# The rows sorted by expert stay in SBUF, transposed, instead of being written to DRAM and read back for each slot

### What does this kernel compute?

```python
def _moe_ref(x, expert_emb, tau, w1, w2):            # x: 3072 x 384, w1: 8 x 384 x 1024, w2: 8 x 1024 x 384
    ...
    logits = xn @ en.T / tau
    expert_idx = np.argmax(logits, axis=1)
    ...
    for e in range(E):
        mask = expert_idx == e
        ...
        h = np.maximum(x[mask] @ w1[e], 0.0)
        out[mask] = gate_w[mask, None] * (h @ w2[e])

def _moe2_ref(x, w1, w2, w3, w_out):
    a = x @ w1
    b = x @ w2
    h = a * b @ w3
    return (h @ w_out).astype(np.float32)
```

### What does the change do?

The attention's rows now pass through a ring of four tiles in SBUF and live in DRAM in the order of the original rows (`rec_dram`). The scatter to `x_sorted` is gone, and so are the loads of each slot and of the gate column. Instead a second, full list is made by TensorE: 24 matmuls of a one-hot matrix against 120 columns (24 windows of 128 places, times tile number, lane number and the gate in three bf16 parts). GpSimd gathers the rows of 512 places at a time with this list. TensorE turns six such batches, ScalarE and VectorE copy them to `xT` in SBUF, and each slot splits its 432 columns from there. The batches 1 to 5 are turned in slots 0 to 4 after the fourth part of the first layer (`TURN_AT`), where before each slot turned the rows of the next one. In slots 0 to 4 the split of the first rows of `mT` is left out; `sem_inc` stands in for it.

```diff
+BATCH = 4
+BATCHES = NT // BATCH
+TURN_AT = 3
+LISTS = 5
...
-    marks = early("marks", [P, SUB + 1])
...
+    gathering = ExitStack()
+    xs = gathering.enter_context(nc.sbuf_tensor("xs", [P, BATCH, DM], F32))
...
-    xs = keep("xs", [P, SUB * PITCH + 40])[:, 0:SUB * PITCH].rearrange("p (i r) -> p i r", r=PITCH)
...
+        def store_x(c, b):
+            sp.wait_ge(x_done, c * B + (b + 1))
+            sp.dma_start(rec_dram[b, run_of(c, 1)].rearrange("a p n -> p (a n)"), x_ring[:, b, :]
+                         ).then_inc(x_stored[b], 16)
...
-        def load_x(t, taken):
-            off = sp.value_load(t_off[0:1, bass.ds(t, 1)], min_val=0, max_val=NTOK)
-            need(sp, turned, taken)
-            sp.dma_start(xs[:, :, 0:ROW], xs_dram[bass.ds(off, SUB * P), :].rearrange("(i p) r -> p i r", p=P)
-                         ).then_inc(xs_landed, 16)
...
-        sp.wait_ge(zero_out, 16 * SUB)
-        sp.wait_ge(scattered, 16 * NT)
+        sp.wait_ge(gathered, 16 * BATCH)
         for c in range(CHUNKS):
             load_piece(e, c, (c + 1) * KF // CHUNKS)
-            if c == 0:
-                load_x(1, KD)
-        sp.dma_start(gi[:], xs_dram[0:NTOK, DM:ROW].rearrange("(i p) r -> p i r", p=P)).then_inc(gi_landed, 16)
...
-                if c == CHUNKS - 1:
-                    load_x(t + 2, t * KD + 2 * KD)
                 load_piece(e, c, t * KF + (KF + (c + 1) * KF // CHUNKS))
...
...
-        pool.wait_ge(pos_done, 1)
+        def gather(w):
+            pool.indirect_dma_start(
+                out=xs[:, w % BATCH, :], out_offset=None, in_=rec_dram.rearrange("b c p n -> (b c p) n"),
+                in_offset=bass.IndirectOffsetOnAxis(ap=ids[:, w:w + 1].bitcast(U32), axis=0)
+                ).then_inc(gathered, 16)
...
         pool.wait_ge(x_done, NT)
-        def scatter(i):
-            pool.indirect_dma_start(
-                out=xs_dram, out_offset=bass.IndirectOffsetOnAxis(ap=pos[:, i:i + 1].bitcast(U32), axis=0),
-                in_=x_rows[:, i * ROW:(i + 1) * ROW], in_offset=None).then_inc(scattered, 16)
...
-            scatter(i)
-        pool.wait_ge(x_stored, 16 * NT)
+        pool.memset(xT[:, KD * NTOK:KD * NTOK + SW], 0.0).then_inc(xT_pad, 1)
+        for r in range(RING):
+            pool.wait_ge(x_stored[r], 16 * (NT // RING))
         pool.wait_ge(ids_done, 1)
-        for k in range(SUB):
-            gather(k)
-        for i in range(6, NT):
-            scatter(i)
-        pool.wait_ge(scattered, 16 * NT)
+        for w in range(BATCH):
+            gather(w)
         pool.wait_ge(w34_lo_done, KF)
         pool.memset(mT[:, :, 0:GRP], 0.0).then_inc(m0_zero, 1)
+        pool.wait_ge(ids_done, 2)
+        for w in range(BATCH, NT):
+            if w % BATCH == 0:
+                pool.wait_ge(turned, KD * (w // BATCH))
+            gather(w)
 
...
-        def turn(t):
-            if isinstance(t, int) and t == 0:
-                pe.wait_ge(xs0_landed, 16 * SUB)
-            else:
-                pe.wait_ge(xs_landed, t * 16)
+        def list_all():
+            pe.wait_ge(full_in, 1)
+            for i in range(NT):
+                mm = pe.matmul(b_y[:, 0:LISTS * NT], hot[:, i, :], full_pairs[:, i].rearrange("p v w -> p (v w)"),
+                               start=(i == 0), stop=(i == NT - 1))
+            mm.then_inc(full_done, 1)
+        def turn(b):
+            pe.wait_ge(gathered, b * (16 * BATCH) + 16 * BATCH)
+            need(pe, xT_act, b * 2)
+            need(pe, xT_dve, b)
             for k in range(KD):
-                for i in range(SUB):
+                for i in range(BATCH):
                     mm = pe.transpose(b_turn[k][:, i * P:(i + 1) * P], xs[:, i, k * P:(k + 1) * P], ident[:])
                 mm.then_inc(turned, 1)
 
                     need(pe, mT_act if k < 2 else mT_dve, t * 2 if k < 2 else t)
...
             first_layer(t, 0)
             for f in range(1, KF):
                 first_layer(t, f)
-                if f == KF - 1:
+                if turning and f == TURN_AT:
                     turn(t + 1)
                 second_layer(t, f - 1)
             second_layer(t, KF - 1)
 
         w34(5)
+        list_all()
         turn(0)
         w34(6)
         w34(7)
         pe.wait_ge(table_done, 1)
         slots = pe.value_load(t_count[0:1, 0:1], min_val=E, max_val=SLOTS)
         pe.wait_ge(w34_lo_done, KF - 2)
-        slot(0)
-        with pe.Fori(1, E) as t:
+        slot(0, True)
+        with pe.Fori(1, BATCHES - 1) as t:
+            slot(t, True)
+        with pe.Fori(BATCHES - 1, E) as t:
             slot(t)
         with pe.Fori(0, (SLOTS - E) // 2) as m:
             with pe.If(m * 2 + E < slots):
...
+                act.wait_ge(turned, k + 1)
                 act.copy(x_hi[:, k, 0:SW], b_turn[k][:, 0:SW]).then_inc(xh_done, 1)
+        def copy_xT(b):
+            for k in range(2):
+                act.wait_ge(turned, b * KD + (k + 1))
+                act.copy(xT[:, bass.ds(b * GRP + k * NTOK, GRP)], b_turn[k][:]).then_inc(xT_act, 1)
+        def split_x(t, off):
+            for k in range(KD):
+                act.copy(x_hi[:, k, 0:SW], xT[:, bass.ds(off + k * NTOK, SW)]).then_inc(xh_done, 1)
...
-                    if isinstance(t, int):
-                        act.wait_ge(m0_zero, 1)
-                    need(act, mT_act, t * 2)
-                    need(act, mT_dve, t)
+                if isinstance(t, int) and f == 1:
+                    copy_xT(0)
+                if turning and f == TURN_AT:
+                    copy_xT(t + 1)
+                if not turning and f == 1:
+                    act.wait_ge(mT_act, t * 2)
+                    act.wait_ge(mT_dve, t)
                     act.copy(m_hi[:], mT[:, :, 0:GRP]).then_inc(m0h_done, 1)
                 if f == KF - 1:
-                    split_x(t + 1)
-                for n in next_pieces(t, f):
+                    if turning:
+                        act.wait_ge(xT_dve, t + 2)
+                    split_x(t + 1, act.value_load(t_off[0:1, bass.ds(t + 1, 1)], min_val=0, max_val=NTOK))
...
-        slot(0)
-        with act.Fori(1, E) as t:
+        act.wait_ge(xT_pad, 1)
+        act.sem_inc(m0h_done, BATCHES - 1)
+        slot(0, True)
+        with act.Fori(1, BATCHES - 1) as t:
+            slot(t, True)
+        with act.Fori(BATCHES - 1, E) as t:
...
-        def take_rows(i):
+        def take_rows(i, r):
+            need(dve, nsq_done, i - RING + 1)
+            if not isinstance(i, int) or i >= RING:
+                dve.wait_ge(x_stored[r], (i - r) * 4)
             dve.wait_ge(xl_at, i + 1)
...
 
         low_w34(0)
         low_w34(1)
+        link(dve.tensor_tensor(in_window, window(NT), by_window(win, NT), ALU.is_equal))
+        low_w34(2)
         dve.wait_ge(list_done, 1)
         link(dve.tensor_reduce(rt[:, 416:416 + SUB], b_x[:, 32:32 + 2 * SUB].rearrange("p (h k) -> p k h", h=2), AXX,
                                ALU.add))
-        dve.tensor_copy(first_ids[:], rt[:, 416:416 + SUB]).then_inc(ids_done, 1)
+        dve.tensor_copy(ids[:, 0:SUB], rt[:, 416:416 + SUB]).then_inc(ids_done, 1)
+        low_w34(3)
+        dve.tensor_tensor(full_pairs[:, :, 0, :], in_window, by_window(tile_no[:], NT), ALU.mult)
+        link(dve.tensor_copy(parts[:, 0, :], gate))
+        link(dve.tensor_tensor(rest1, gate, parts[:, 0, :], ALU.subtract))
+        dve.tensor_scalar(full_pairs[:, :, 1, :], in_window, lane_no[:, 0:1], None, ALU.mult)
+        link(dve.tensor_copy(parts[:, 1, :], rest1))
+        link(dve.tensor_tensor(rest2, rest1, parts[:, 1, :], ALU.subtract))
+        dve.tensor_tensor(full_pairs[:, :, 2, :], in_window, by_window(parts[:, 0, :], NT), ALU.mult)
+        link(dve.tensor_copy(parts[:, 2, :], rest2))
+        dve.tensor_tensor(full_pairs[:, :, 3, :], in_window, by_window(parts[:, 1, :], NT), ALU.mult)
+        dve.tensor_tensor(full_pairs[:, :, 4, :], in_window, by_window(parts[:, 2, :], NT), ALU.mult).then_inc(full_in, 1)
...
+        def copy_xT(b):
+            dve.wait_ge(turned, b * KD + KD)
+            dve.tensor_copy(xT[:, bass.ds(b * GRP + 2 * NTOK, GRP)], b_turn[2][:]).then_inc(xT_dve, 1)
...
+        def split_x(t, off):
             for k in range(KD):
                 dve.wait_ge(xh_done, t * KD + (k + 1))
-                low(x_lo[:, k, 0:SW], b_turn[k][:, 0:SW], x_hi[:, k, 0:SW]).then_inc(xl_done, 1)
...
+                low(x_lo[:, k, 0:SW], xT[:, bass.ds(off + k * NTOK, SW)], x_hi[:, k, 0:SW]).then_inc(xl_done, 1)
+        low_w34(4)
+        dve.wait_ge(full_done, 1)
+        link(dve.tensor_reduce(rt[:, 416:416 + NT], b_y[:, 0:2 * NT].rearrange("p (v w) -> p w v", v=2), AXX, ALU.add))
+        dve.tensor_reduce(gate_sorted, b_y[:, 2 * NT:LISTS * NT].rearrange("p (v w) -> p w v", v=3), AXX, ALU.add)
+        link(dve.tensor_copy(ids[:, SUB:], rt[:, 416 + SUB:416 + NT]))
+        link(dve.tensor_tensor(g2[:], gate_sorted, gate_sorted, ALU.mult))
+        dve.sem_inc(ids_done, 1)
+        for f in range(KF // 2):
```

(211 more changed lines are left out.)

33 lines of the change are left out of this document (11 added, 22 removed).

### What does the profiler show before the change?

How to read it: one execution, slowest core, us unless ns; L and a number is a source line. 1 busy time by engine, 2 the same in 40 slices (tenths; PEclk the granted TensorE clock), 3 DMA queues, 4 the chain that set the end, 5 groups by cost and what they waited for, 6 DMA issues and landing times.

```text
span 731.6 us, 13675 instructions
## 1 busy us (share of the span) xinstructions
PE 722.7 (99%) x4859; PEld 647.7 (89%) x4859; DVE 329.0 (45%) x533; ACT 280.1 (38%) x518; POOL 203.1 (28%) x239
## 2 busy tenths in 40 slices
PE   7999999999999999999999999999999999999997
PEld 6999999966799999999999988988988989889887
DVE  6777776657447556455555541211212213113121
ACT  5666666434135535445354433212123022021130
POOL 5767666408710000000000002215024042041242
PEclk9999999999999999999999999999999999999999
DMA  7788885245478445254443550000000000010001
GB/s 220 203 255 241 264 250 143 67 132 183 150 240 230 117 141 172 86 153 127 132 148 92 167 146 29 1 11 32 1 22 22 0 32 11 0 43 0 17 27 43
DMA packets 81727, 79.52 MB, mean 109 GB/s; under 512 B 23880, under 2 KB 69960, under 8 KB 81696
## 3 DMA queue, kind: packets, MB, share of 16 engines
q1 hardware_dynamic: 78368, 68.88, 31.8%
q0 software_dynamic: 3328, 10.25, 3.8%
HBM read 64.09 MB, written 15.02 MB: 108 GB/s over the span
## 4 chain that ended last, share of the span: by engine, by line
PE 95%; DVE 2%; issue 1%; DMA 1%; ACT 0%; SPq 0%; POOLq 0%; POOL 0%; ACTq 0%; DVEq 0%
PE bank L797 14%; PE bank L799 14%; PE bank L798 14%; PE b_a L797 9%; PE b_a L798 9%; PE b_a L799 9%; PE b_a L655 4%; PE bank L664 3%; PE bank L704 3%; PE bank L684 3%; PE bank L695 3%; PE bank L731 3%; PE b_a L731 2%; PE bank L675 1%; PE bank L809 1%; PE bank L646 1%
## 5 line engine op out<-in xcount | busy, mean ns | idle before, releaser
L614 POOL TENSOR_TENSOR p_lo<-prod,p_hi 128x512 fp32r<-128x512 f32 x42 | 53.9, 1284 | 429.5 <-ACT p_hi L1056 429.5
L1053 ACT COPY a_sb<-b_a 128x512 f32<-128x512 f32 x48 | 28.3, 589 | 217.7 <-PE bank L799 217.7
L1385 DVE TENSOR_TENSOR prod<-bank,a_sb 128x512 f32<-128x512 f32 x48 | 33.2, 692 | 162.7 <-ACT a_sb L1053 162.7
L1015 ACT ACTIVATE h_hi<-b_a 128x432 fp32r<-128x432 f32 x64 | 34.1, 532 | 118.1 <-PE b_a L799 118.1
L1348 DVE SCALAR_TENSOR_TENSOR h_lo<-b_a,h_hi 128x432 fp32r<-128x432 f32 x64 | 38.9, 607 | 89.4 <-ACT h_hi L1015 89.4
L797 PE MATMUL bank<-h_hi,w_hi 128*128 128x432 f32 x192 | 70.1, 365 | 0.3 <-DVE h_lo L1348 0.3
L1276 DVE TENSOR_TENSOR w_lo<-w_raw,w_hi 128x768 fp32r<-128x768 f32 x72 | 67.4, 955 | 5.1 <-ACT w_hi L991 0.2
L797 PE MATMUL b_a<-x_hi,w_hi 128*128 128x432 f32 x192 | 69.0, 359 | 0.0
L799 PE MATMUL b_a<-x_hi,w_lo 128*128 128x432 f32 x192 | 68.8, 358 | 0.0
L798 PE MATMUL b_a<-x_lo,w_hi 128*128 128x432 f32 x192 | 68.7, 358 | 0.0
L799 PE MATMUL bank<-h_hi,w_lo 128*128 128x432 f32 x192 | 68.7, 358 | 0.0
(11 more groups left out here) (196 smaller groups left out, 1442.1 us busy)
## 6 DMA issues: line engine op xcount, KB each, us to landing
w_raw<-sets SPq DMA_DIRECT2D x80, 192.0 KB, 3.4
w_raw<-sets SPq DMA_DIRECT2D x40, 384.0 KB, 4.2
ring_all<-qkvf SPq DMA_DIRECT2D x24, 384.0 KB, 4.2
xs<-x_sorted SPq DMA_DIRECT2D x9, 772.0 KB, 6.2
ring_f<-qkvf SPq DMA_DIRECT2D x24, 192.0 KB, 4.1
ring_all<-qkvf SPq DMA_DIRECT2D x24, 192.0 KB, 3.4
x_recurrence<-x_all SPq DMA_DIRECT2D x24, 192.0 KB, 3.6
w_sb<-w_t SPq DMA_DIRECT2D x8, 512.0 KB, 4.7
```

The costliest lines, as they stand in the source:

```text
L614: pool.tensor_tensor(p_lo[:, f, :], prod[:, f % 2, :], p_hi[:, f, :].bitcast(F32), ALU.subtract).then_inc(pl_done, 1)
L1015: act.activation(h_hi[:, f % 2, 0:SW], b_h[f % 2][:, 0:SW], ACT.Relu).then_inc(hh_done, 1)
L1053: act.copy(a_sb[:, f % 2, :], b_a[f % 2][:]).then_inc(as_done, 1)
L1385: dve.tensor_tensor(prod[:, f % 2, :], b_b[f % 2][:], a_sb[:, f % 2, :], ALU.mult).then_inc(pr_done, 1)
```

### How long did it take before?

| | |
|---|---|
| time, median of 3 runs | 733.57 us (732.68 to 733.87) |
| profiled execution | 733.33 us, span 731.6 us |
| TensorE (PE) busy | 722.7 us, 99% of the span |
| VectorE / ScalarE / GpSimd busy | 329.0 / 280.1 / 203.1 us |
| TensorE's share of the chain that ended last | 95% |
| granted clock | 1.00 |
| transposes of sorted rows (L809) | 108 (9 turns of 12), 182.1 to 427.4 us |
| waits of TensorE, all together | 5.0 us: 4.5 us in the start of the attention, 0.3 us for `h_lo`, 0.2 us for the ranks |
| loads of sorted rows | 9 of 772 KB, median 6.2 us to landing |

### What did the forecast say?

TensorE, busy for 99% of the span, was taken as the bound: 3.9 us saved on turns and 1.3 us added for the list make minus 2.6 us; with 0.3 us allowed for waits, 731.3 us, range 729.8 to 733.8.

### Faster or slower?

Change in run time: +0.54%.

The changed kernel takes 737.25 us (median of 9 runs, 735.54 to 738.91), against 733.44 us before (10 runs): a ratio of 1.0054, 95% interval 1.0044 to 1.0065. It is slower by 0.5%, though the scatters and 8.7 MB of DMA traffic are gone (79.52 to 70.80 MB, HBM writes 15.02 to 9.49 MB). GpSimd is busy for 4.4 us less only (203.1 to 198.7), as it gathers all rows now. The profiled execution took 736.08 us, span 734.2.

What follows compares the result with a forecast made beforehand.

Steps and rivals of the forecast that it cites:

- The sum on TensorE's own work: On TensorE: 6 turns instead of 9 save 3.9 us, the full list adds 1.3 us; in sum minus 2.6 us.
- the 0.3 us that were allowed for new waits: Allowance of 0.3 us for batch 1's gathers before its turn and for the last ring tiles, whose stores are issued late.
- VectorE's longer chain: Before the table: five products of 576 elements, 0.77 us each, 5 to 6 us in all, ending near 178 us.
- The tightest place: Batch 1: gathers after the last w34 part and a memset land near 205 us; TensorE reaches the turn near 206.
- The rival that made the kernel slower: VectorE's chain delays last w34 part some 4 us, also memset and gathers; TensorE waits in slot 0; 736 us; slower 0.12.
- only TensorE's own work and new waits count: Whole kernel: TensorE is busy 99% of the span, so the scatters and loads that go away cost nothing now.

### Why was the prediction wrong?

The main cause is one more copy of the slot's code in TensorE's program. The change writes the loop over the slots as two, one that turns rows and one that doesn't. After them TensorE jumps over the never used code of extra slots to group 0, and that jump, free before, now costs 4.4 us of idle time and then 1.6 us at half clock. With the jump taken out of TensorE's program alone, the changed kernel took 731.1 us instead of 737.25. With the loop split in two and nothing else changed, the old kernel took 737.95 us instead of 733.19. Both are needed: the jump without the split cost the old kernel nothing (733.11 us without the jump, 733.38 with it), and the split without the jump left no gap.

- **The sum on TensorE's own work was nearly right.** Forecast: 3.9 us less for three turns, 1.3 us more for the full list. Measured: the stretch of the slots is 3.4 us shorter, the list took 1.26 us, so 2.1 us are saved where 2.6 were forecast. That the changed kernel without the jump takes 731.1 us, for a forecast of 731.3 with it, is partly luck: the 0.5 us that were forecast and not saved are made up by the 0.3 us that were allowed for new waits and did not come, and by an attention that ended 0.3 us earlier in that profile, for a reason that no run shows.
- **VectorE's longer chain was sized rightly.** The products of 576 elements took 0.75 us for 0.77 forecast, all inputs of the list were done at 175.7 us where 178 was forecast, and the last part of `w34` was split at 194.5 us, as before, still after 1.13 us of idle time.
- **The tightest place held.** The turn of the second batch of gathered rows, forecast at 206 us with its rows there at 205, began at 204.35 us without idle time; the last of its gathers was issued at 200.4. The rival that made the kernel slower, 736 us by a late `w34` part and late gathers, came near the measured time by a mechanism that didn't happen.
- **The failed step: "only TensorE's own work and new waits count", with waits looked for in data alone.** The forecast gave 0.3 us to new waits, all of them for data, and left out how the instructions reach TensorE. Measured: nothing for data, 4.4 us idle at the jump and 1.6 us by the lower clock behind it. The diff showed it: a second loop with a whole slot of 144 matmuls unrolled in it, ahead of a loop whose unused body is passed over four times. The trace before had a hint, a 16 KB instruction packet that ended at 430.47 us, 0.8 us before group 0 started. That the jump needed a fetch could be seen there; that the fetch would come too late could not.
- **How the stall is made up.** With the unused body cut to 12 transposes, idle time fell from 4.4 to 1.4 us and one of the two 16 KB packets went away, so 3.0 us hang on the length of the jump. With 12 idle transposes put back into slots 5 to 7, where the old kernel had its turns, it fell to 3.4 us, so the missing turns account for about 1.0 us. The old kernel with its loop split, which kept those turns, idles for 3.0 us, 1.3 us less. Lengthening the unused body by 12 transposes, to the length that it had before, changed nothing (4.5 us, 737.58 us).
- **The fetch is TensorE's, and the stall ends with it.** In all experiments only TensorE's program was edited. The packets of queue 8 in the span changed with it, those of queue 14, the other one with instructions, did not. In the kernels that stall, group 0 starts 0.0 to 0.6 us after a packet has ended (its start and the time it took, added up):

| kernel | packets of queue 8 / 14 | last packet before group 0 ended | group 0 started | idle before it |
|---|---|---|---|---|
| before | 17 / 14 | 430.47 | 431.23 | 0.04 |
| before, no jump | 16 / 14 | none from 425 us on | 432.06 | none |
| before, loop split in two | 18 / 14 | 433.71 | 434.03 | 3.04 |
| changed | 18 / 15 | 432.24 | 432.25 | 4.37 |
| changed, no jump | 17 / 15 | none from 425 us on | 428.65 | none |
| changed, 12 transposes more in the unused body | 19 / 15 | 432.31 | 432.53 | 4.54 |
| changed, 12 transposes more in slots 5 to 7 | 19 / 15 | 435.52 | 436.09 | 3.43 |
| changed, unused body of 12 transposes | 17 / 15 | 429.84 | 430.99 | 1.36 |

The Trainium skill, page "Runtime: NRT & Kernel Launch", section on instruction fetch mechanics, has a rule for this: code comes in pages of 16 KB, only the next page is fetched ahead, and a taken branch whose target isn't in the window of two pages waits for a fetch. The traces agree in the size of a packet of queue 8 (16 KB; those of queue 14 have 8 KB), in the second packet ahead of group 0 wherever the stall is long (3.0 to 4.5 us), and in its absence where the body is short. How much code lies ready at the jump no run here shows.

What stays open: why one more copy of a slot ahead of the jump makes it stall, when the body that is passed over is no longer than before (144 matmuls, 156 before). It isn't one more fetch: from 425 us on both kernels fetch five packets of queue 8, and the second, at 435.06 us before, comes at 431.24 us after, ahead of group 0 instead of within it. The packet that the split adds comes at 348.3 us, in the first pass of the second loop, and no wait of TensorE is seen there. So where the borders of the fetched pages fall in the program would be the first thing to vary, by more than the 12 transposes tried here. Also open is the 1.2 us by which the attention ended earlier: in the profile of before ten warm-up transposes ahead of the first scores took 2.34 us, after the change 1.25 us. It was so in four of five profiles of changed kernels and in none of three of the old one, and no run isolates why. It doesn't decide the attention's end either: with the same quick start, the changed kernel with the short unused body began its ranks at 160.8 us, later than the kernel before at 160.2.

### What carries over to other kernels?

When TensorE is the bound and never idle, look for what a change adds to its program, not only to its work: another unrolled copy of a long loop body, or a long unused branch in front of hot code, can cost several microseconds at a single place. Put code that is rarely needed where the common path doesn't have to jump over it, and look in the new profile for an idle time on TensorE with the releaser "issue", with an instruction packet just before its end. A releaser that is named there can be chance too: the gap at this place carried VectorE's name in three of the five kernels that had it.

### What did the hardware show beyond that?

- A gap of 4.4 us on TensorE cost 1.6 us more through the clock: from 432.25 to 436.16 us the granted clock was 0.56, and 512-column matmuls came every 0.43 us instead of 0.23. The cost varied: with the unused body longer by 12 transposes the gap of 4.5 us was followed by 2.8 us more to the first copy of `a_sb`. After a gap of 3.0 us (the old kernel with its loop split) the same 0.43 us appeared and cost 1.4 us; after one of 1.4 us (the short unused body) it did not, with 0.23 us from the second matmul on.
- A matmul of 120 columns in bf16, with its own weights each time, took 53 ns on average (1.26 us for 24), 0.44 ns a column, close to the matmuls of 432 columns (0.20 us, 0.46 ns a column). With 8 columns 24 of them took 0.58 us, 24 ns each.
